# A left-over tile of 64 query rows laid over all 128 partitions, two head pairs in each half

### What is the reference?

```python
# attention over keys and values pooled by 8: q, k, v are 8 batches x 8 heads x 576 rows x 64
k_p = k.reshape(B, H, Sp, pool, D).mean(axis=3)          # Sp = 72
v_p = v.reshape(B, H, Sp, pool, D).mean(axis=3)
scores = scale * np.matmul(q, k_p.transpose(0, 1, 3, 2))
attn = np.exp(scores - np.max(scores, axis=-1, keepdims=True))
attn = attn / (np.sum(attn, axis=-1, keepdims=True) + 1e-09)
x = np.matmul(attn, v_p)                                 # then as 4608 tokens x 512
# soft mixture of experts: 8 experts, 4 slots each, F = 1024
logits = x @ phi
d = softmax of logits over the tokens; c = softmax of logits over the slots
slot_input = d.T @ x                                     # 32 slots x 512
slot_out[e] = np.maximum(slot_input[e] @ w1[e], 0.0) @ w2[e]
x = c @ slot_out
# dense layer: u = h * softmax(h) with h = x @ w_in, layer norm with g_ln, then @ w_out
```

### What was edited?

The left tile is laid over 128 partitions: heads 0 to 3 (pairs 0 and 1) of its 64 rows stand on partitions 0 to 63, heads 4 to 7 (pairs 2 and 3) on partitions 64 to 127. Two DMAs load it instead of one. Two transposes of 128 columns replace four. The four score products stay, each with 64 columns of weights, but go alternately to the left and the right half of the array (`tile_position`) and fill 128 output partitions. Maximum, subtraction, exponential, sum and division go over 128 partitions and 288 columns instead of 64 and 576. The attention transposes become three for each half (six instead of five), `lt_t` has six products instead of five, and `lt` is copied twice side by side so that the logits of the left tile appear on both halves. `dexp` gets a sixth slot: one for the upper and one for the lower half, each zero on the other half, so that `dat_t` still adds four products for the tile, now over 128 rows; its exponential is three ScalarE operations instead of one. Some constants are set by more memsets at the start.

```diff
...
 NB = len(BLOCKS)
+LPAIRS = PAIRS // 2
+LOFF = LPAIRS * PAIR % P
+LSKIP = LPAIRS * PAIR // P
+LNB = NB - LSKIP
+LEND = LOFF + LNB * P
...
-        def head_sums(n, par, t):
-            return attn[0:n, par, t, :].rearrange("p (j w) -> p j w", w=PAIR)[:, :, 1:].rearrange("p j (h c) -> p j h c", c=HEAD)
-        def head_cols(n, par, t):
-            return head_sums(n, par, t)[:, :, :, 0:SP]
+        def tile_pairs(t):
+            return LPAIRS if t == TILES - 1 else PAIRS
+        def pair_rows(par, t):
+            first = LOFF if t == TILES - 1 else 0
+            return attn[:, par, t, first:first + tile_pairs(t) * PAIR].rearrange("p (j w) -> p j w", w=PAIR)
+        def head_sums(par, t):
+            return pair_rows(par, t)[:, :, 1:].rearrange("p j (h c) -> p j h c", c=HEAD)
+        def head_cols(par, t):
+            return head_sums(par, t)[:, :, :, 0:SP]
+        def per_head(stat, t):
+            return stat[:, 0:2 * tile_pairs(t)].rearrange("p (j h) -> p j h", h=2)
         def h_banks(par):
...
             def load_q(b, par, tiles=range(TILES)):
...
                     if t < 4:
-                        o, i = qb[par][:, t, :], q_main[:, t]
-                    else:
-                        o, i = ql[par][0:ROWS[4], :], q_left
-                    sp.dma_start(o.rearrange("p (h d) -> p h d", h=H), row(i, b)).then_inc(sem(f"q_in{par}{t}"), 16)
+                        sp.dma_start(qb[par][:, t, :].rearrange("p (h d) -> p h d", h=H), row(q_main[:, t], b)).then_inc(sem(f"q_in{par}{t}"), 16)
+                        continue
+                    for hh in range(2):
+                        sp.dma_start(ql[par][LEFT * hh:LEFT * (hh + 1), 0:DM // 2].rearrange("p (h d) -> p h d", d=D),
+                                     row(q_left[:, :, H // 2 * hh:H // 2 * (hh + 1), :], b)).then_inc(sem(f"q_in{par}{t}"), 16)
             def load_w(e, layer):
...
             def exps(tile):
-                a = head_cols(ROWS[tile[2]], tile[1], tile[2])
+                a = head_cols(tile[1], tile[2])
                 act.wait_ge(sem("s_sub"), num(tile) + 1)
...
             def lt_evac(tile):
-                n = ROWS[tile[2]]
                 act.wait_ge(sem("lt_ps"), num(tile) + 1)
-                copy(lt[bit(tile)][:, 0:n], b_lt[:, 0:n]).then_inc(sem("lt_sb"), 1)
+                o, i = lt[bit(tile)][:, :], b_lt[:, 0:P]
+                if tile[2] == TILES - 1:
+                    o, i = o.rearrange("p (a n) -> p a n", a=2), b_lt[:, 0:LEFT][:, None, :].to_broadcast([P, 2, LEFT])
+                copy(o, i).then_inc(sem("lt_sb"), 1)
             def aT_evac(tile, hf):
-                n = ROWS[tile[2]]
                 act.wait_ge(sem("aT_ps"), num(tile) * 2 + (hf + 1))
-                if hf == 0:
-                    o, i = aT[bit(tile)][:, 0:4, 0:n], b_aT[0][:, :].rearrange("p (k n) -> p k n", k=4)[:, :, 0:n]
+                if tile[2] == TILES - 1:
+                    n = slice(LEFT * hf, LEFT * (hf + 1))
+                    o, i = aT[bit(tile)][:, 0:LNB, n], b_aT[hf][:, :].rearrange("p (k n) -> p k n", n=P)[:, 0:LNB, 0:LEFT]
+                elif hf == 0:
+                    o, i = aT[bit(tile)][:, 0:4, :], b_aT[0][:, :].rearrange("p (k n) -> p k n", k=4)
                 else:
-                    o, i = aT[bit(tile)][0:BLOCKS[4], 4, 0:n], b_aT[1][0:BLOCKS[4], 0:n]
+                    o, i = aT[bit(tile)][0:BLOCKS[4], 4, :], b_aT[1][0:BLOCKS[4], 0:P]
                 copy(o, i).then_inc(sem("aT_sb"), 1)
             def v72_evac(b, par):
...
             def d_exp(b):
                 act.wait_ge(sem("dlog"), b + 1)
-                act.activation(dexp[:, :, :], dlog[:, :, :], ACT.Exp).then_inc(sem("d_ready"), 1)
+                act.activation(dexp[:, 0:4, :], dlog[:, 0:4, :], ACT.Exp)
+                for hh in range(2):
+                    r = slice(LEFT * hh, LEFT * (hh + 1))
+                    last = act.activation(dexp[r, 4 + hh, :], dlog[r, 4, :], ACT.Exp)
+                last.then_inc(sem("d_ready"), 1)
             def dat_evac(b):
...
         def _(dve):
...
             dve.memset(kblk[0][:, :, :], 0.0)
-            dve.memset(c_all[64:P, :, 4, :], NEG)
-            pair_cols = attn[:, :, :, :].rearrange("p a t (j w) -> p (a t j) w", w=PAIR)
-            dve.memset(pair_cols[:, :, 0], 1.0)
             for hh in range(2):
-                dve.memset(pair_cols[:, :, 1 + hh * HEAD + SP], TINY)
+                dve.memset(dexp[LEFT * (1 - hh):LEFT * (2 - hh), 4 + hh, :], 0.0)
+            for pad in (slice(0, LOFF), slice(LOFF + LPAIRS * PAIR, LEND)):
+                dve.memset(attn[:, :, 4, pad], 0.0)
+            for pair_cols in (attn[:, :, 0:4, :].rearrange("p a t (j w) -> p a (t j) w", w=PAIR),
+                              attn[:, :, 4, LOFF:LOFF + LPAIRS * PAIR].rearrange("p a (j w) -> p a j w", w=PAIR)):
+                dve.memset(pair_cols[:, :, :, 0], 1.0)
+                for hh in range(2):
+                    dve.memset(pair_cols[:, :, :, 1 + hh * HEAD + SP], TINY)
             dve.memset(acc_slot[:, :], 0.0)
...
                     dve.wait_ge(sem("dat_ps"), place_used)
-                dve.tensor_tensor(head_cols(n, tile[1], tile[2]), sc,
-                                  mx[:, :, :, None].to_broadcast([n, PAIRS, 2, SP]), ALU.subtract).then_inc(sem("s_sub"), 1)
+                dve.tensor_tensor(head_cols(tile[1], t), sc,
+                                  mx[:, :, :, None].to_broadcast([P, tile_pairs(t), 2, SP]), ALU.subtract).then_inc(sem("s_sub"), 1)
             def sums(tile, early=False):
-                n, par, g = ROWS[tile[2]], bit(tile), num(tile)
-                a = head_sums(n, tile[1], tile[2])
+                t, par, g = tile[2], bit(tile), num(tile)
                 dve.wait_ge(sem("s_exp"), g + 1)
-                dve.tensor_reduce(ssum[par][0:n, :].rearrange("p (j h) -> p j h", h=2), a, AX.X, ALU.add).then_inc(sem("ssum"), 1)
+                dve.tensor_reduce(per_head(ssum[par], t), head_sums(tile[1], t), AX.X, ALU.add).then_inc(sem("ssum"), 1)
                 dve.wait_ge(sem("ssum"), g + 1)
...
                     dve.wait_ge(sem("attn_ready"), g - 1)
-                dve.reciprocal(srec[par][0:n, :], ssum[par][0:n, :]).then_inc(sem("srec"), 1)
+                m = 2 * tile_pairs(t)
+                dve.reciprocal(srec[par][:, 0:m], ssum[par][:, 0:m]).then_inc(sem("srec"), 1)
             def batch_logits(b):
...
             def logit_evac(tile):
-                n = ROWS[tile[2]]
                 dve.wait_ge(sem("l_ps"), num(tile) + 1)
-                o = batch_logits(tile[0])[0:n, tile[2], :]
-                dve.tensor_copy(o, b_lt[0:n, P:P + SLOTS]).then_inc(sem("l_sb"), 1)
+                dve.tensor_copy(batch_logits(tile[0])[:, tile[2], :], b_lt[:, P:P + SLOTS]).then_inc(sem("l_sb"), 1)
             def vT_copy(b):
...
             def qT_t(tile, early=False):
                 b, par, t = tile
-                n, g = ROWS[t], num(tile)
+                g = num(tile)
                 pe.wait_ge(sem("ident_ready"), 1)
-                pe.wait_ge(sem(f"q_in{par}{t}"), (b - par) * 8 + 16)
+                if t == 4:
+                    pe.wait_ge(sem(f"q_in{par}{t}"), (b - par) * 16 + 32)
+                else:
+                    pe.wait_ge(sem(f"q_in{par}{t}"), (b - par) * 8 + 16)
                 if not early:
                     pe.wait_ge(sem("qT_sb"), g)
-                for j in range(PAIRS):
-                    m = P if j == 0 else n
-                    i = ql[par][0:m, j * P:(j + 1) * P] if t == 4 else qb[par][:, t, j * P:(j + 1) * P]
-                    last = pe.transpose(b_qT[:, j * P:j * P + m], i, ident[0:m, 0:m])
+                for j in range(tile_pairs(t)):
+                    i = ql[par][:, j * P:(j + 1) * P] if t == 4 else qb[par][:, t, j * P:(j + 1) * P]
+                    last = pe.transpose(b_qT[:, j * P:(j + 1) * P], i, ident[:, :])
                 last.then_inc(sem("qT_ps"), 1)
             def scores(tile, early=False):
                 b, par, t = tile
-                n, g = ROWS[t], num(tile)
+                g = num(tile)
                 pe.wait_ge(sem("qT_sb"), g + 1)
...
                     pe.wait_ge(sem("s_sub"), g)
-                for j in range(PAIRS):
-                    last = pe.matmul(s_view[0:n, j, 0:2 * SP], qT[bit(tile)][:, j, 0:n],
-                                     kblk[par][:, j, :], start=True, stop=True)
+                if t == 4:
+                    for j in range(LPAIRS):
+                        for hh in range(2):
+                            r = slice(LEFT * hh, LEFT * (hh + 1))
+                            last = pe.matmul(s_view[r, j, 0:2 * SP], qT[bit(tile)][:, j, r], kblk[par][:, LPAIRS * hh + j, :],
+                                             start=True, stop=True, tile_position=(0, LEFT * hh))
+                else:
+                    for j in range(PAIRS):
```

(68 more changed lines are left out.)

### What did one profiled run look like?

The page is one execution under the profiler, slowest core; times in us unless marked ns, Lnnn a source line. Parts: engine busy times, 40 slices in busy tenths (PEclk is TensorE's granted clock), DMA queues, the critical chain, the costliest instruction groups (busy, mean ns, idle before and its releaser), DMA issues.

```text
span 455.7 us, 10020 instructions
## 1 busy us (share of the span) xinstructions
PE 437.3 (96%) x3477; PEld 339.5 (75%) x3477; DVE 324.2 (71%) x551; ACT 264.5 (58%) x586; POOL 257.5 (57%) x349
## 2 busy tenths in 40 slices
PE   7799999999999989999889999999999999999997
PEld 6576777878787875444568788888888888888876
DVE  5788797888879784745488997777777777777311
ACT  2688778677777753215277756565665556666310
POOL 3769977788878230112014436666666676666540
PEclk9999999999999999999999999999999999999999
DMA  8979798998999958999700076666666666666732
GB/s 255 299 188 269 203 329 236 347 267 296 298 248 363 345 173 301 356 384 396 275 1 23 25 145 140 136 135 140 139 138 135 135 117 142 129 130 134 158 76 46
DMA packets 125743, 91.71 MB, mean 201 GB/s; under 512 B 104968, under 2 KB 105232, under 8 KB 123792
## 3 DMA queue, kind: packets, MB, share of 16 engines
q1 hardware_dynamic: 120544, 82.08, 66.0%
q10 hardware_dynamic: 5168, 9.24, 5.9%
HBM read 66.13 MB, written 9.44 MB: 166 GB/s over the span
## 4 chain that ended last, share of the span: by engine, by line
PE 81%; DMA 6%; DVE 5%; SPq 3%; ACT 2%; issue 2%; POOL 1%; DVEq 0%
PE banks L1693 13%; PE banks L1695 13%; PE banks L1694 13%; PE banks L1308 8%; DMA wslot<-in_moe_w 5%; PE banks L1365 5%; PE banks L1296 4%; PE banks L1381 3%; PE banks L1665 3%; PE banks L1414 3%; PE banks L1555 2%; PE banks L1389 2%; PE banks L1577 2%; PE banks L1316 1%; DMA ql<-in_q 1%
## 5 line engine op out<-in xcount | busy, mean ns | idle before, releaser
L1693 PE MATMUL banks<-wo_hi,uh 128*128 128x512 f32 x280 | 109.6, 391 | 0.2
L1695 PE MATMUL banks<-wo_hi,ul 128*128 128x512 f32 x280 | 109.0, 389 | 0.0
L1694 PE MATMUL banks<-wo_lo,uh 128*128 128x512 f32 x280 | 109.0, 389 | 0.0
L605 POOL TENSOR_TENSOR ul<-u_col,uh 128x1024 fp32r<-128x1024 f32 x30 | 72.2, 2406 | 15.7 <-ACT uh L634 14.5
L528 POOL TENSOR_TENSOR attn<-attn,srec 128x576 f32<-128x576 f32 (+1 forms) x40 | 45.9, 1149 | 36.6 <-DVE srec L968 36.5
L873 ACT ACTIVATE sq<-u,st 128x1024 f32<-128x1024 f32 x36 | 41.5, 1153 | 39.9 <-DVE u L1190 39.9
L1693 PEld LDWEIGHTS banks<-wo_hi,uh 128*128 128x128 f32 x280 | 52.6, 188 | 11.9 <-issue 0.7
L1695 PEld LDWEIGHTS banks<-wo_hi,ul 128*128 128x128 f32 x280 | 52.6, 188 | 11.0
L1694 PEld LDWEIGHTS banks<-wo_lo,uh 128*128 128x128 f32 x280 | 52.6, 188 | 10.7
L1190 DVE SCALAR_TENSOR_TENSOR u<-banks,ex 128x1024 f32<-128x1024 f32 x35 | 42.7, 1223 | 21.1 <-ACT ex L864 20.9
L1180 DVE TENSOR_REDUCE st<-banks 128x1 f32<-128x1024 f32 x35 | 42.7, 1220 | 18.6 <-PE banks L1665 18.6
(11 more groups left out here) (192 smaller groups left out, 783.9 us busy)
## 6 DMA issues: line engine op xcount, KB each, us to landing
wslot<-in_moe_w SPq DMA_DIRECT2D x13, 2048.0 KB, 11.2
u_col<-u_blk SPq DMA_DIRECT2D x240, 64.0 KB, 2.2
qb<-in_q SPq DMA_DIRECT2D x32, 256.0 KB, 6.7
out<-osb ACTq DMA_DIRECT2D x32, 256.0 KB, 2.6
vraw<-in_v SPq DMA_DIRECT2D x8, 640.0 KB, 5.7
kraw<-in_k SPq DMA_DIRECT2D x7, 640.0 KB, 9.7
vraw<-in_v SPq DMA_DIRECT2D x8, 512.0 KB, 4.0
kraw<-in_k SPq DMA_DIRECT2D x7, 512.0 KB, 8.6
```

The source lines that it names most:

```text
L605: pool.tensor_tensor(ul[par][:, :, :].rearrange("p c (q t) -> p (c q) t", q=4), v, uh[par][:, :, :].bitcast(F32).rearrange("p c (q t) -> p ...
L1693: pe.matmul(ps[4 + par], uh[par][:, c, :], wo_hi[:, c, :], start=(c == 0), stop=False)
L1694: pe.matmul(ps[4 + par], uh[par][:, c, :], wo_lo[:, c, :], start=False, stop=False)
L1695: last = pe.matmul(ps[4 + par], ul[par][:, c, :], wo_hi[:, c, :], start=False, stop=(c == FC - 1))
```

### What were the times without the change?

| | before |
|---|---|
| median of three runs | 456.94 us (455.74 to 457.05) |
| the profiled execution | time 457.49 us, span 455.7 us |
| granted TensorE clock | 1.00 of full speed |
| TensorE matmul busy | 437.3 us, 96% |
| VectorE, ScalarE, GpSimd busy | 324.2, 264.5, 257.5 us |
| chain that ended last | TensorE 81%, DMA 6%, VectorE 5%, ScalarE 2%, GpSimd 1% |

### What did the forecast say?

TensorE was taken as the bound (busy 19.98 of 20.00 us): 5.6 us saved in 8 batches, about 1 back at the last tile, less 0.4, 0.5 and 0.7, gives 5.0 us; forecast 452.0 us, range 449.5 to 455.5.

### Faster or slower?

Run time went down by 0.95%.

The changed kernel took 452.62 us, the median of 7 runs (451.51 to 454.44), against 457.05 us (455.74 to 459.14) for the kernel before beside it: a ratio of 0.9905, 95% interval 0.9879 to 0.9932. The profiled execution took 453.55 us, with a span of 451.7 us.

What follows compares the result with a forecast made beforehand.

Steps and rivals of the forecast that it cites:

- Score products 0.55 us less: Per left tile on TensorE: four score products, two by two on different array columns, fall from 1.20 to 0.65 us.
- Two q transposes for four: Per left tile on TensorE: two q transposes instead of four, at 0.66 us for four, save 0.30 us.
- Six attention transposes for five: Per left tile on TensorE: six attention transposes instead of five, at 0.52 us for five, lose 0.10 us.
- The extra product with `vphi`: Per left tile on TensorE: six products instead of five, at 0.39 us for five, lose 0.05 us.
- the forecast's 0.70: Net TensorE time saved per left tile, 0.70 us; times 8 batches, 5.6 us.
- The shorter operations "count for little inside the loop": Inside the batch loop, shorter VectorE, ScalarE and GpSimd operations count for little, as TensorE is the bound; no size given.
- unnamed 0.7 us for gaps: Over the whole gain: another 0.7 us taken off for gaps that don't close.
- The last left tile: On the chain: its maximum, subtraction and exponential (0.68 us) halve, giving about 1 us back.
- the three exponentials of `dexp`: At the end of the first stage: the three-part exponential costs about 0.4 us.
- The second load for the first left tile: At the first left tile: its second load costs perhaps 0.5 us.
- Reaching the end: Expert stage: waits 21.65 us for weights, but the whole backlog shifts with the first stage's end; DMA has room before.
- The way to a slower end: Batches: eight more DMA issues make DMA the pace, the halves' products don't overlap; about 458.5 us; slower given 0.05.

### Why was the prediction right, and where its steps were off?

The forecast was 452.0 us against 457, and 452.6 was measured.

**The main cause.** TensorE paces the batches of the first stage, and in a left tile it now sheds 0.71 us net: batches of 20.16 us became batches of 19.45 us, and the five traced between equal marks (the `dat_t` group that opens in each batch) went from 100.81 to 98.30 us. With the score products of the changed kernel issued twice, so that their group took 1.20 us again, five batches took 99.44 us and the kernel 454.09 beside 457.5: the side-by-side products are worth 1.1 us of the 2.5. The other 1.4 us has no run of its own; the rows put it on two q transposes instead of four (from their start to the end of the scores behind them 1.35 us instead of 1.77). The shorter operations of the other engines gained nothing inside the loop by themselves: with them alone put into the kernel before the batches stayed at 20.16 us. That they are needed there once TensorE is quicker is read from rows, not tried: with TensorE's work alone cut in the kernel before (two q transposes and two score products instead of four, 0.61 us from start to start), the slot maximum came only 0.05 to 0.13 us before its use, the batches fell by only 0.23 to 0.44 us, and the kernel took 454.59 us beside 457.24. Outside the loop they pay directly, in the last batch, where the chain goes through them: alone they made the kernel 1.6 us faster (455.89 beside 457.5). From the last of the marks to the last spread of the slot maximum over the partitions (`mb_t`) the changed kernel took 0.78 us less than the one before, the kernel with the shorter operations alone 0.86 us less, and the one with TensorE's part alone 0.14 us less.

**Score products 0.55 us less.** Right, a little smaller: 1.20 to 0.71 us, 0.49. Products on different columns of the array overlap, as the eight that took 0.71 us in the trace before had shown. The Trainium skill says so too ("Different tiles can execute LdWeights and Matmul in parallel", TensorEngine Tiling (Array Packing), Key Properties); the traces agree.

**Transposes.** Two q transposes for four were forecast 0.30 us shorter. Their records are 0.22 us shorter (0.66 to 0.44), but the scores behind them also end sooner, and from start to start 0.42 us is saved. With two of the four left out and one of the two left still of 64 rows it was only 0.13, so the full shape seems to count for more than the number; the two were not tried apart. Six attention transposes for five were to cost 0.10 us. Their records are shorter (0.41 us against 0.52), but the next group starts 0.54 us behind their start, where it was 0.55: no cost and no gain. The extra product with `vphi` cost 0.02 us instead of 0.05. These terms add up to 0.89 us, and 0.18 us is given back at other groups. So the net 0.71 us beside the forecast's 0.70 is luck in part: the q transposes were worth more than was thought, the products less, and small losses that the sum does not have took the rest.

**The shorter operations "count for little inside the loop".** Half right, and the weakest step of the argument. Taken alone it holds. But it was read from VectorE's busy share (16.92 of 20 us), and a share doesn't show slack. VectorE's slot maximum was ready 0.8 us before TensorE used it; a quicker TensorE leaves 0.17 us of that, even with the operations halved. Then whatever delays VectorE reaches the batch. Two of five batches lost 0.66 and 0.40 us against 19.45, behind pauses of VectorE of 0.48 and 0.22 us, and the forecast had for this only an unnamed 0.7 us for gaps in all eight.

**The edges.** The last left tile was to give 1 us back, and the three exponentials of `dexp` were to cost 0.4. The first is nearly right: maximum, subtraction and exponential went from 2.13 to 1.31 us in the last batch. So is the second: the product that needs `dexp` started 0.71 us behind its first exponential, where it was 0.38. Before, ahead of the product that starts at 169.56:

```profile
169.18 0.32 ACT L704 ACTIVATE dexp<-dlog 128x160 f32<-128x160 f32 x1
```

After, ahead of the product that starts at 165.06:

```profile
164.35 0.30 ACT L726 ACTIVATE dexp<-dlog 128x128 f32<-128x128 f32 x1
```

But the sum also counts TensorE's 0.70 us for the last batch, where the chain goes through the other engines. Together 1.3 us were forecast for that stretch, and it got 0.78 us shorter. The second load for the first left tile was to cost 0.5 us, and no run shows that cost: TensorE waited 0, 1.1, 0.8, 0.4 and 0.3 us for it in five traces with two loads, and 0.8, 0.4 and 0.3 us in three with one.

**Reaching the end.** The forecast said that the backlog of weights shifts with the end of the first stage, so that the lead passes through. That is right in substance. Its ground was misread: it took the 21.65 us of DMA on the chain for a wait, but they are a weight transfer that lasted so long while TensorE worked on (busy for 43.1 of the 45 us from 183 to 228). TensorE's own waits for weights there were two:

```profile
216.80 1.93 PE L1555 MATMUL banks<-wslot,slotT 128*32 128x256 f32 x32 [0.91 <-DMA wslot<-in_moe_w]
...
222.14 1.92 PE L1577 MATMUL banks<-wslot,hz 128*32 128x512 f32 x16 [0.59 <-DMA wslot<-in_moe_w]
```

Two things don't clearly belong to the change. First, the profiled execution lost 2.2 us of its lead of 4.6 us at the end of the first stage. From the last spread of the slot maximum to the first expert product it took 7.89 us, with a wait of 0.59 us for a load and a stretch at the lower clock; the kernel before took 5.68. With the order of the score products, the place of one load or the number of score products changed, none of which saved time, it took 5.87. In the first two of these the first expert product comes at 179.66 and 179.44 instead of 180.41. Second, from the first expert product to the dense layer's first one the trace before took 45.8 us, all seven later traces 44.0 to 44.6 us, even those of kernels in which nothing of that stage or of its loads was changed. The difference is made up by the 1.50 us of waits above; the later traces have 0 to 0.55 us of such waits. There is only one trace of the kernel before, so whether this 1.2 us or more is part of the gain or a slow passage of that one execution is not settled. Without it the lead at the first expert product (182.84 against 179.66) is 3.2 us of the 4.4 us measured: in the trace with the products' order changed, about 0.4 us comes from ahead of the first mark, 2.25 from five batches, 0.75 from the last one, and 0.2 is lost behind it. So the total is near the forecast's 5.0 partly by luck: what its sum is made of gave 3.2 us, and the rest stands in the expert stage, where it had no gain.

**The way to a slower end** (products that don't overlap, DMA pacing the batches) did not come about: the DMA share rose from 0.96 to 0.98 between 50 and 150 us, and no wait of TensorE there ended with a DMA.

### What carries over to other kernels?

Lay a short tile over all partitions when its products leave half of the array's columns unused: products on the two halves ran in 0.59 of the time, and every elementwise operation on the tile shortened as well. Before counting a saving on the pacing engine in full, find the other engines' slack at each hand-over (when the result is ready against when it is used); a busy share of 84% said nothing of a slack of 0.8 us, and a saving of 0.7 us per batch used nearly all of it. Count a saving on TensorE from the start of a group to the start of the next: the attention transposes' records became 0.11 us shorter and gained 0.01, the q transposes' 0.22 and gained 0.42. When a hand-over becomes late, moving its consumer only passes the wait on if the producer is behind with everything that follows.

### What did the runs show of the hardware?

- In the two orders tried, issue order did not decide the overlap. With both products of one half issued first, then both of the other, the four still took 0.72 us (0.71 when alternating, 1.20 one behind the other on the same half), and in both traces their records start in pairs 0.01 us apart. The Trainium skill lists a "partial reorder window" in TensorE's queue (TensorE: Matmul & The Clock Gate, opening table), with weight loads pulled ahead. The trace agrees in that the first product of the second half did not wait for those issued ahead of it; what was reordered it doesn't show.
- What stands ahead of a group counts in the group. The eight score records of 128 columns behind the left tile's q transposes took 1.18 us to the next start when one or more of these were of 64 rows, and 1.07 when both were full. Why was not tried.
- VectorE stood still for 0.47 to 0.49 us ("issue") ahead of the first `vphi` copy of one batch, and 0.22 us two batches later, in all five traces of the changed kernel and its variants, and never in the three with the attention layout of before. It comes at the turn of the loop over pairs of batches. What causes it was not tried.
- Two `vT` copies of VectorE took 0.97 or 0.98 us in most batches of the changed kernel and its variants, but 1.04, 1.42, 1.30 and 2.03 us in the second traced batch of four of them, and these batches were 20.11, 20.41, 20.32 and 21.04 us long: nearly the same added time. What stretched the copies was not tried.
- The slot maximum, one column of 128 values, took 1.07 or 1.08 us in the five traced batches of the changed kernel and 0.16 us in the last batch. In the last batch GpSimd had far less to do (busy 3.20 of 15 us from 160 on, 12.98 of 20 from 130 on); that this is the cause was not tried. It lies on the chain whose slack the change used up.
- After idle times of 0.61 and 0.59 us of TensorE close together the granted clock was 0.85 and 0.80 in two windows of 5 us, so at its lower level (1.2 GHz) in a part of each; a group of 40 records took 2.28 us there and 1.46 us in four other traces, at a clock of 1.00.
